# Attention with two MLPs: turning q and k of a head pair as one block, and moving their halves by DMA

**Trace summary.** The page is one execution under the profiler, slowest core; times in us unless marked ns, Lnnn a source line. Parts: engine busy times, 40 slices in busy tenths (PEclk is TensorE's granted clock), DMA queues, the critical chain, the costliest instruction groups (busy, mean ns, idle before and its releaser), DMA issues.

```text
span 1121.7 us, 17096 instructions
## 1 busy us (share of the span) xinstructions
PE 1095.4 (98%) x6128; PEld 927.2 (83%) x6128; DVE 647.5 (58%) x1483; ACT 428.3 (38%) x819; POOL 324.2 (29%) x379
## 2 busy tenths in 40 slices
PE   4999999999999999999999999999999999999998
PEld 4777787778768888888889998988888888899997
DVE  5888888888956554454455578743433433433432
ACT  4888888888834332232233232211111111111111
POOL 4867676767775300000000048440000000000000
PEclk9999999999999999999999999999999999999999
DMA  6443434243234000000000013110010010010101
GB/s 133 98 102 65 97 76 85 65 96 84 52 94 150 1 1 1 1 1 1 1 1 1 1 51 119 57 39 0 1 38 1 1 38 1 1 38 1 29 1 29
DMA packets 92705, 46.18 MB, mean 41 GB/s; under 512 B 58832, under 2 KB 84432, under 8 KB 92624
## 3 DMA queue, kind: packets, MB, share of 16 engines
q1 hardware_dynamic: 92624, 45.10, 16.3%
HBM read 30.93 MB, written 4.72 MB: 32 GB/s over the span
## 4 chain that ended last, share of the span: by engine, by line
PE 90%; DVE 6%; ACT 2%; issue 1%; DMA 1%; SPq 0%; ACTq 0%; DVEq 0%
PE ps_h L938 33%; PE ps_y L964 33%; PE ps_scores L833 8%; PE ps_o L917 8%; PE ps_pt L847 5%; PE ps_rem L804 3%; DVE neg_max L669 1%; DVE act_out L712 1%; DVE g_lo L725 1%; PE ps_rem L852 1%; DVE g_hi L722 1%; ACT mid L562 1%; DVE mid L709 1%; DMA k_stack<-k_stack 0%; ACT q_stack L506 0%
## 5 line engine op out<-in xcount | busy, mean ns | idle before, releaser
L938 PE MATMUL ps_h<-x_halves,w_late 128*128 128x512 f32 (+1 forms) x1440 | 316.0, 368 | 0.0
L938 PEld LDWEIGHTS ps_h<-x_halves,w_late 128*128 128x128 f32 x1440 | 263.7, 188 | 36.2
L565 ACT ACTIVATE act_out<-ps_h 128x512 f32<-128x512 f32 (+1 forms) x80 | 44.5, 556 | 330.8 <-PE ps_h L938 327.6
L964 PE MATMUL ps_y<-g_hi,w_late 128*128 128x512 f32 (+1 forms) x480 | 146.7, 368 | 2.9 <-DVE g_lo L725 2.9
L964 PE MATMUL ps_y<-w_late,g_hi 128*128 128x512 f32 x432 | 142.2, 390 | 0.0
L716 DVE TENSOR_TENSOR act_out<-ps_h,act_out 128x512 f32<-128x512 f32 (+1 forms) x80 | 51.0, 638 | 145.8 <-ACT act_out L565 145.8
L669 DVE TENSOR_REDUCE neg_max<-ps_scores 128x1 f32<-128x576 f32 x144 | 103.3, 753 | 44.2 <-PE ps_scores L833 43.7
L722 DVE CAST g_hi<-act_out 128x512 fp32r<-128x512 f32 (+1 forms) x160 | 74.5, 466 | 90.4 <-PE ps_y L964 87.1
L382 POOL TENSOR_SCALAR prob<-prob,row_inv 128x576 f32<-128x576 f32 x144 | 106.2, 749 | 69.9 <-DVE row_inv L701 66.7
L725 DVE TENSOR_TENSOR g_lo<-act_out,g_hi 128x512 fp32r<-128x512 f32 (+1 forms) x160 | 120.6, 754 | 5.5
L515 ACT ACTIVATE expd<-ps_scores,neg_max 128x576 f32<-128x576 f32 x144 | 102.1, 742 | 45.5 <-DVE neg_max L669 45.5
(11 more groups left out here) (88 smaller groups left out, 1612.8 us busy)
## 6 DMA issues: line engine op xcount, KB each, us to landing
k_stack<-k_stack SPq DMA_DIRECT2D x32, 288.0 KB, 4.0
w_raw<-in_moe_w_in_dram SPq DMA_DIRECT2D x24, 256.0 KB, 2.8
w_raw<-in_moe_w_out_dram SPq DMA_DIRECT2D x24, 256.0 KB, 3.0
out_dram<-xy SPq DMA_DIRECT2D x18, 256.0 KB, 3.0
qk_raw<-in_q_dram SPq DMA_DIRECT2D x15, 288.0 KB, 4.1
qk_raw<-in_k_dram SPq DMA_DIRECT2D x15, 288.0 KB, 4.7
v_keys<-in_v_dram SPq DMA_DIRECT2D x32, 128.0 KB, 2.2
w_raw_late<-in_moe_w_in_dram SPq DMA_DIRECT2D x8, 256.0 KB, 5.3
```

The costliest lines, as they stand in the source:

```text
L938: last = nc.tensor.matmul(ps_h[:, c % 2, 0:width], w_in_block(w, c, kt), x_halves[:, x, kt, 0:width], start=kt == 0 and (w, x) == (0, 0), ...
L964: last = nc.tensor.matmul(o, stays, moves, start=c == 0 and (w, g) == (0, 0), stop=c == NC - 1 and (w, g) == (1, 0))
```

**Timings so far.**

| What | us |
|---|---|
| median of three runs | 1124.94 |
| profiled execution, its own time | 1123.62 |
| its span | 1121.7 |
| busy over the whole span: TensorE / VectorE / ScalarE / GpSimd | 1095.4 / 647.5 / 428.3 / 324.2 |
| busy from 120 to 180 us: TensorE / VectorE / ScalarE / GpSimd | 59.51 / 52.11 / 50.51 / 42.78 |
| swapped copy of k, 288 KB each, 32 of them: issue to landing | 4.0 |

**Computes.**

```python
# q, k, v: (4, 8, 576, 64)
scores = q @ k.transpose(0, 1, 3, 2) / sqrt(64)
thresh = scores.max(-1, keepdims=True) - tau
scores = where(scores >= thresh, scores, -1e9)
attn = exp(scores - scores.max(-1, keepdims=True))
attn = attn / (attn.sum(-1, keepdims=True) + 1e-9)
x = (attn @ v).transpose(0, 2, 1, 3).reshape(2304, 512)
h = x @ w1_in
x = where(h >= 1, h, where(h <= -1, 0, (h + 1)**2 / 4)) @ w1_out
h = x @ w2_in
out = (h - tanh(h)) @ w2_out
```

**Modification.** Each pair's raw q and k of both heads now lie side by side, and TensorE turns the two heads together, four turns a pair (p below is the pair's number, y the turn) where there were eight. ScalarE copies the turned block to `turned` (q scaled on the way). GpSimd then takes high and low there: k's high and low halves are written to the partitions that their head has after the turn (`native`), and q's to `q_high` and `q_low`. DMA moves within SBUF fill the other half of k's stack and all of q's stack (eleven moves a pair where there were two swaps). In pair 0, ScalarE and VectorE make the halves straight from PSUM, q is loaded through ScalarE's queue, and the first four tiles are scored directly from `q_high`, `q_low` and the native parts of k's stack by four products of 64 rows. Early weight loads and splits are spread over later pairs.

```diff
-    QK_LOADS, V_LOADS = 2 * 16, 4 * 16
+    QK_LOADS, V_LOADS = 4 * 16, 4 * 16
+    K_MOVES, Q_HI_MOVES, Q_LO_MOVES = 4 * 16, 3 * 16, (2 * 16, 3 * 16)
+    NSPLIT = 9
+    DIRECT_TILES = 4
...
-            qk_raw = sb(att, "qk_raw", [NB, 2, 2, 2 * NBT, D])
-            qk_halves = sb(att, "qk_halves", [NB, 2, 2 * NBT, 2 * D])
+            qk_raw = sb(att, "qk_raw", [NB, 2, 2, NBT, 2, D])
+            turned = sb(att, "turned", [P, 2, 2, S])
+            q_high = sb(att, "q_high", [P, S], F32R)
+            q_low = sb(att, "q_low", [P, S], F32R)
             q_stack = sb(att, "q_stack", [P, 2, 2, QW], F32R)
...
+        def turn_tiles(p):
+            if p == 1:
+                return [(0, 0)] * 4
+            return [(TPP * p - p % 2 - 14 + 2 * y, 0) for y in range(4)]
+        K_PIECES = (slice(0, HALF), slice(HALF, S))
+        Q_PIECES = (slice(0, G1), slice(G1, S))
+        K_HI_PARTS, K_LO_PARTS, Q_HI_PARTS, Q_LO_PARTS = (1, 2), (4, 6), 7, (8, 9)
+        def split_tiles(p):
+            if p == 1:
+                return (0, 0, 0, 0, 2, 2, 4, 4, 6)
+            return [TPP * p - p % 2 + d for d in (-10, -10, -10, -8, -8, -6, -6, -4, -4)]
+        TURNS = [(at, p, y) for p in range(1, NPAIR) for y, at in enumerate(turn_tiles(p))]
+        SPLITS = [(at, p, part) for p in range(1, NPAIR) for part, at in enumerate(split_tiles(p))]
...
+            def move_k(p):
+                for head in range(2):
+                    if p == 0:
+                        sp.wait_ge(first_hi_done, 4)
+                    else:
+                        sp.wait_ge(split_done, NSPLIT * (p - 1) + K_HI_PARTS[head])
+                    sp.dma_start(k_stack[other(head), p % 2, head, 1, :].bitcast(F32),
+                                 k_stack[native(head), p % 2, head, 0, :].bitcast(F32)).then_inc(
+                                     k_moved, 16)
+                for head in range(2):
+                    if p == 0:
+                        sp.wait_ge(first_lo_done, 4)
+                    else:
+                        sp.wait_ge(split_done, NSPLIT * (p - 1) + K_LO_PARTS[head])
+                    sp.dma_start(k_stack[other(head), p % 2, head, 0, :].bitcast(F32),
+                                 k_stack[native(head), p % 2, head, 1, :].bitcast(F32)).then_inc(
+                                     k_moved, 16)
+            def move_q(p):
+                if p == 0:
+                    sp.wait_ge(first_hi_done, 6)
+                else:
+                    sp.wait_ge(split_done, NSPLIT * (p - 1) + Q_HI_PARTS)
+                for head in range(2):
+                    for cols in q_parts(head, slice(0, S)):
+                        sp.dma_start(
+                            q_stack[native(head), p % 2, head, q_place(head, cols)].bitcast(F32),
+                            q_high[native(head), cols].bitcast(F32)).then_inc(q_hi_moved, 16)
+                for piece in range(2):
+                    if p == 0:
+                        sp.wait_ge(first_lo_done, 6)
+                    else:
+                        sp.wait_ge(split_done, NSPLIT * (p - 1) + Q_LO_PARTS[piece])
+                    for head in range(2):
+                        for cols in q_parts(head, Q_PIECES[piece]):
+                            sp.dma_start(
+                                q_stack[other(head), p % 2, head, q_place(head, cols)].bitcast(F32),
+                                q_low[native(head), cols].bitcast(F32)).then_inc(
+                                    q_lo_moved[piece], 16)
...
+            for head in range(2):
+                sp.dma_start(qk_raw[:, 0, 0, :, head, :], qk_view[0][0][:, head]).then_inc(
+                    first_loaded, 16)
             sp.dma_start(tau_col[:], tau.partition_broadcast(P)).then_inc(tau_loaded, 16)
-            for x in (1, 0):
-                for head in range(2):
-                    rows = slice(head * NBT, (head + 1) * NBT)
-                    sp.dma_start(qk_raw[:, 0, x, rows, :], qk_view[x][0][:, head]).then_inc(
-                        (qk_loaded[0], first_loaded)[x], 16)
-            load_qk(1, 1, False)
-            swap_k(0, 0)
-            load_v(0, 0, False)
-            load_chunk(0)
-            load_qk(2, 0)
-            swap_k(1, 1)
-            load_v(1, 1, False)
-            load_chunk(1)
-            pair_step(2, 0)
-            load_chunk(2)
-            pair_step(3, 1)
-            with sp.Fori(2, NPAIR // 2 - 1) as i:
-                for par in range(2):
-                    pair_step(2 * i + par, par)
-            pair_step(NPAIR - 2, 0)
-            load_chunk(3)
-            pair_step(NPAIR - 1, 1)
+            load_qk(1)
+            for p in range(NPAIR):
+                move_k(p)
+                if 0 < p < NPAIR - 2:
+                    load_qk(p + 2)
+                move_q(p)
+                load_v(p)
+                if p == 0:
+                    load_qk(2)
+                if p in (0, 1, 6, NPAIR - 3):
+                    load_chunk((0, 1, 6, NPAIR - 3).index(p))
...
-            def split_qk(b, p, x):
-                pp, par = PPB * b + p, p % 2
-                which, head = (1, 1, 0, 0)[x], x % 2
-                rows = slice(head * NBT, (head + 1) * NBT)
-                raw = qk_raw[:, par, which, rows, :]
-                hi = qk_halves[:, which, rows, 0:D]
-                pool.wait_ge(qk_loaded[par], QK_LOADS * (PPB // 2 * b + p // 2 + 1))
-                wait_apart(pool, prep_turned, 8 * pp - 8 + 2 * x + 2, pool_passed)
-                nc.gpsimd.tensor_scalar(hi.bitcast(F32R), raw, 1.0, 1.0, ALU.mult,
-                                        ALU.mult).then_inc(qk_hi_done, 1)
-                pool.wait_ge(qk_hi_done, 4 * pp - 4 + x + 1)
-                nc.gpsimd.tensor_tensor(qk_halves[:, which, rows, D:2 * D], raw, hi,
-                                        ALU.subtract).then_inc(qk_lo_done, 1)
+            def split_qk(p, part):
+                done = NSPLIT * (p - 1)
+                raw = turned[:, p % 2]
+                if part < 2:
+                    if part == 0:
+                        pool.wait_ge(prep_copied, 4 * (p - 1) + 2)
+                        if p >= 2:
+                            pool.wait_ge(scores_ready, TPP * (p - 1))
+                    rows = native(part)
+                    nc.gpsimd.tensor_scalar(k_stack[rows, p % 2, part, 0, :], raw[rows, 0, :], 1.0,
+                                            1.0, ALU.mult, ALU.mult).then_inc(split_done, 1)
+                elif part < 6:
+                    head, cols = (part - 2) // 2, K_PIECES[part % 2]
+                    rows = native(head)
+                    pool.wait_ge(split_done, done + K_HI_PARTS[head])
+                    nc.gpsimd.tensor_tensor(k_stack[rows, p % 2, head, 1, cols], raw[rows, 0, cols],
+                                            k_stack[rows, p % 2, head, 0, cols],
+                                            ALU.subtract).then_inc(split_done, 1)
+                elif part == 6:
+                    pool.wait_ge(split_done, done + K_LO_PARTS[1])
+                    pool.wait_ge(prep_copied, 4 * (p - 1) + 4)
+                    pool.wait_ge(q_hi_moved, Q_HI_MOVES * p)
+                    for piece in range(2):
+                        pool.wait_ge(q_lo_moved[piece], Q_LO_MOVES[piece] * p)
+                    if p == 1:
+                        pool.wait_ge(scores_ready, DIRECT_TILES)
+                    nc.gpsimd.tensor_scalar(q_high[:], raw[:, 1, :], 1.0, 1.0, ALU.mult,
+                                            ALU.mult).then_inc(split_done, 1)
+                else:
+                    cols = Q_PIECES[part - 7]
+                    pool.wait_ge(split_done, done + Q_HI_PARTS)
+                    nc.gpsimd.tensor_tensor(q_low[:, cols], raw[:, 1, cols], q_high[:, cols],
+                                            ALU.subtract).then_inc(split_done, 1)
...
+            def copy_turn(p, y):
+                which, cols = prep_part(y)
+                act.wait_ge(prep_turned, 4 * p + y + 1)
+                if y % 2 == 0 and p >= 3:
+                    act.wait_ge(split_done, NSPLIT * (p - 3) + (K_LO_PARTS[1], Q_LO_PARTS[1])[which])
+                src, o = turn_bank(p, y), turned[:, p % 2, which, cols]
+                if which == 0:
+                    nc.scalar.activation(o, src, ACT.Copy).then_inc(prep_copied, 1)
+                else:
+                    nc.scalar.activation(o, src, ACT.Identity, scale=q_scale[:, 0:1]).then_inc(
+                        prep_copied, 1)
...
-            def turn_prep(b, p, y, prologue=False):
-                n = 8 * (PPB * b + p)
-                which, head, piece = prep_part(y)
-                bank = prep_bank(y, prologue)
-                if prologue:
-                    pe.wait_ge(first_lo_done, y // 2 + 1)
-                    if y >= 4:
-                        pe.wait_ge(prep_stacked, y - 3)
+            def turn_prep(p, y):
+                which, cols = prep_part(y)
```

(192 more changed lines are left out.)

1 line of the change is left out of this document (removed).

**Effect.** New time over old: 0.9872, so faster.

The changed kernel takes 1110.14 us (median of four runs, 1109.02 to 1112.69) where the kernel before took 1124.95 in the same comparison: 0.9872 of it, 95% interval 0.9860 to 0.9884, 14.8 us faster. The forecast was 1106 us, a gain of 19 us: 16 from the steady part of the attention stage and 3 from its start.

The account below looks back on a forecast made before the run. TensorE was taken to bound the attention stage, with a VectorE floor under light steps. 1124.9 - 16 (steady part) - 3 (start) = 1106 us, range 1095 to 1121; faster 0.84, within 0.2% 0.05, slower 0.11.

Parts of the forecast that it names:

- 3 us from the start: Start of attention stage: first scores about 5 us sooner without k's swap; 3 us kept, as the fifth tile needs pair 0's moves.
- TensorE bounds the stage, and shed turns shorten it: Attention stage: TensorE, busy 59.5 of 60 us, sets the time; turning matmuls fall from 24 to 12 a pair.
- A group of three turns is worth 0.41 us, a pair 1.64 us: Attention stage, TensorE: a pair saves four groups of three turns at 0.41 us, 15 pairs about 25 us.
- A VectorE floor takes a third of it: Attention stage: steps light on TensorE cannot go below VectorE's 3.63 us, so about two thirds of the saving is kept.
- 16 us from the steady part: Attention stage: about two thirds of the 25 us of TensorE work saved over 15 pairs reaches the end.
- The way to be slower: Attention stage: q's low moves land after first scores want them, 2 us in 15 pairs, 30 us, 1136 us; slower 0.11.
- GpSimd's longer split is hidden: Attention stage, GpSimd: the split grows to an estimated 6.8 from 6.05 us a pair, within its idle time.

**Why the forecast held, and why its sum was right in part by luck.**

The main cause, outright: the change makes the kernel 14.8 us faster (1124.95 to 1110.14 us) because TensorE, which sets the sum of the steps in the attention stage, has 12 turning matmuls a pair of heads in place of 24. With twelve transposes a pair put back on TensorE (for pairs 2 to 15), and nothing else, the changed kernel took 1121.21 us: 11.1 us of the 14.8, and 0.85 of the 1.08 us a pair by which the steady part had shrunk (18.61 to 17.53). "Us a pair" is a tenth of the time between the row maxima of two score tiles that lie ten pairs apart (tiles 34 and 124). The forecast of 1106 us was 16 us from this steady part and 3 us from the start.

- *TensorE bounds the stage, and shed turns shorten it.* Right, by the run just named. ScalarE's halved copies are not the cause: with nearly as much ScalarE work put back where nobody waits for it (15.5 us a pair, 15.7 before the change and 14.0 with it), the kernel took 1109.89 us.
- *A group of three turns is worth 0.41 us, a pair 1.64 us.* This term was mis-sized: four groups were worth 0.85 us when put back, and 1.08 us with all that changed around them. 0.41 us is the length of the row, from the first start to the last modelled end. The matmuls behind it start before that end. TensorE's weight loads and its matmuls of that place, before the change (timeline: start us, us, instruction):

```profile
154.52 0.29 PEld L804 LDWEIGHTS ps_rem<-ident,qk_halves 96*128 96x128 f32 x3
...
154.76 1.10 PEld L833 LDWEIGHTS ps_scores<-k_stack,q_stack 128*128 128x128 f32 x8
```

```profile
154.78 1.31 PE L833 MATMUL ps_scores<-k_stack,q_stack 128*128 128x288 f32 x8
```

The turns' loads start at 154.52 us and the next matmuls' loads at 154.76: 0.24 us from start to start, and the scores' matmuls start 0.19 us after the turns' first at 154.59. Over ten pairs, the eight groups of a pair took 0.24 us each from their first start to the next matmul's. Put back on the chip, a group cost 0.21 us: four are 0.85 us a pair, not 1.64. The Trainium skill states the mechanism ("TensorE: Matmul & The Clock Gate", section "Step-by-step: what each phase is for"): the drain of one matmul overlaps the fill of the next, so that a matmul in a stream costs less than its latency. This trace agrees, 0.41 us against 0.19 to 0.24.

- *A VectorE floor takes a third of it.* Wrong. It was read from one step of 3.63 us in which VectorE did not idle. Without two small VectorE instructions a step (about 0.27 us), the changed kernel took 1110.28 us and the kernel before 1125.00: no difference in either. In the changed kernel the step with no VectorE idle shortened by 0.15 us, from 3.50 to 3.35, and the step behind it lengthened by as much.
- *16 us from the steady part.* Measured: 14.4 us between the row maxima of tiles 16 and 142. This is luck: two thirds of 1.64 is 1.09 us a pair, next to the measured 1.08, but as the product of a price that is too high and a discount that does not exist. What the runs show is 0.85 us a pair that comes back with TensorE's work and 0.23 us that does not, not even with ScalarE's work put back as well (1120.72 us). By TensorE's starts, 0.18 of this 0.23 lies between a step's first turned probability and its first score (5.48 us a pair before, 5.29 with the transposes back, 4.30 with the change alone). There the kernel before had its turn behind the turned remainder, and the transposes put back stand ahead of it. Whether the 0.23 us is a gain of the new order, or what the shed turns cost at their old place beyond 0.21 us a group, no run separates.
- *3 us from the start.* Wrong: -0.5 us by tile 16. The first scores did come 4.7 us sooner (9.72 against 14.46 us). The lead was lost in two ways. TensorE waited 1.2 us for pair 2's q, which the turn placed at the fifth tile needs, and 2.3 us for the q moves that pair 1's first tiles need. Both were issued in order on one queue: the q of pair 2 at 19.07 us, behind moves and loads of the first pair; the q moves of pair 1 from 26.33 us, behind the loads of pair 3. The DMA share between 14 and 30 us rose from 0.63 to 0.92. And TensorE stayed slow for longer. The scores of the seventh and eighth tile, after the change and before it:

```profile
25.66 2.27 PE L974 MATMUL ps_scores<-k_stack,q_stack 128*128 128x288 f32 x8
```

```profile
27.35 1.31 PE L833 MATMUL ps_scores<-k_stack,q_stack 128*128 128x288 f32 x8
```

The eight turned probabilities ahead of these scores took 1.91 us after the change and 1.04 us before it. An estimate from these two pairs of rows is a loss of 1.8 us (2.27 - 1.31 + 1.91 - 1.04). No run tried another order of the transfers, so how the lost lead divides between waits and slow matmuls is not shown.

- *The way to be slower: q's low moves come too late in every pair, 2 us each.* They did so once, in pair 1, for 2.3 us; the profile lists no such wait in the other 14 pairs. The link and its size were right; that the placement of the splits kept it off the path is plausible, and no run moved them.
- *GpSimd's longer split is hidden.* Right: busy 48.1 of 60 us against 42.8 (14.1 us a pair against 13.3), and it shows in TensorE's waits only where its normalising does, for 2.8 us in the 240 us from 60 to 300.

What can still make ScalarE matter is its place. The same extra pass right beside the copy of a turn, ahead of the copies that TensorE's outputs wait for, took the kernel to 1119.77 us, with TensorE busy 57.9 of 60 us. Of TensorE's three stretches in a step only the one from the first score to the first output grew, from 6.37 to 7.10 us a pair.

**What to carry to other kernels.**

Price a piece of a busy engine's work by the distance from its start to the start of what follows, not by the length of its row: here 0.24 against 0.41 us, and 0.21 when put back on the chip. Where the piece stands in the queue may count too: 0.23 us a pair did not come back with the work in another place. Before calling an engine a floor because it did not idle in one step, look at the step behind it; if that one grows by what the first loses, the sum is set elsewhere. An earlier first result is worth only what the first loads and moves, and a TensorE that is still slow, let through afterwards.

**What the runs showed of the hardware that was not expected.**

TensorE's busy time hides changes of this size. It was 59.5 of 60 us at 18.61 us a pair, 59.7 at 17.53, and 59.7 again at 18.38 with the transposes put back. The Trainium skill ("Perfetto Trace Analysis", section "Identifying the Most-Contended Engine") says that matmul busy time is no good measure of how close a kernel is to its limit, since matmuls are pipelined, and names the achieved share of peak arithmetic and the weight loads' busy share instead. Here the weight loads' busy time fell from 47.80 to 46.67 us in the 60 us from 120 on, from 47.28 to 47.12 in the 60 us ahead of them and from 48.06 to 47.20 behind: 1.5% over the three, where a pair got 5.8% shorter. As a share of time it hardly shows the change either; the length of a pair does.

A printed clock of 1.00 is not always a recorded one. In the run with the change but without the addition of 1e-9 to the row sums, the profile has a granted clock of 0.50, the lower of the two levels (1.2 GHz), from 18 to 26 us, and eight score matmuls there take 2.26 us (in the second row: us, then busy us and instructions of TensorE, its weight loads, VectorE, ScalarE and GpSimd, granted clock, DMA share, GB/s):

```profile
18.50 2.26 PE L972 MATMUL ps_scores<-k_stack,q_stack 128*128 128x288 f32 x8 [1.99 <-DVE prob L794]
```

```profile
18.00:26.00 8.00, 4.94 (x22) 4.65 (x23) 4.79 (x16) 2.79 (x6) 7.17 (x10) 0.50 0.96 223
```

In the profile of the changed kernel the same matmuls take the same 2.26 us, and the row prints 1.00:

```profile
19.95 2.26 PE L974 MATMUL ps_scores<-k_stack,q_stack 128*128 128x288 f32 x8 [1.99 <-DVE prob L794]
```

```profile
18.00:26.00 8.00, 4.88 (x21) 4.59 (x22) 6.62 (x23) 3.79 (x7) 6.63 (x10) 1.00 0.96 225
```

But that trace holds no clock record ahead of 28.40 us, where one begins at the full level (2.4 GHz); the row counts the time without a record as 1.00. In the kernel before the first record begins at 22.11 us, at the full level too. TensorE had worked without a break from 23.38 us in the changed kernel; in the kernel before it had from 18.64 to 21.84 us and then waited. The rows agree with these times: eight score matmuls with nothing in their way take 2.26 to 2.27 us ahead of them, and 1.29 to 1.31 us later in the steady part. So the changed kernel reached the full level some 6 us later, which is part of the lost lead at its start. Where a stretch may lie ahead of the first clock record, the lengths of like rows are the better witness.
